# Re-ordered queues in the dense part: one output copy, one rounding and the last batch's layer sums

## The edit

In the three batches that have a successor, ScalarE copies output chunk 0 ahead of the high parts of z chunk 2, and chunks 1 and 2 after them. VectorE rounds theta chunk 3 (turns) ahead of the low cosines of chunks 1 and 2. In the last batch, the layer sums x2_sums stand closer together among the taps, with seven taps ahead of the last sum in place of thirteen; the value products move a little among the taps; ScalarE's last two sigmoids stand ahead of the last two high parts; and the last low gated part moves from GpSimd to the end of VectorE's queue.

```diff
--- before.py
+++ after.py
@@ -1112,13 +1112,15 @@
                     act.wait_ge(z_done, b * 2 * NC + 2 * c + i + 1)
                     nc.scalar.activation(chunk(z[i][0], c), t, ACT.Copy).then_inc(zh_done, 1)
 
-            def trigs(b, th):
+            def trigs(b, th, between=None):
                 c = th * CH
                 trig(b, c)
                 trig(b, c + 1)
                 high_z(b, c)
                 trig(b, c + 2)
                 high_z(b, c + 1)
+                if between:
+                    between()
                 high_z(b, c + 2)
 
             def high_u(b, th):
@@ -1149,8 +1151,8 @@
                     act.wait_ge(gv_done, b * U + i + 1)
                     nc.scalar.activation(half(uu[0], i), half(gatec, i), ACT.Copy).then_inc(gh_done, 1)
 
-            def copy_out(b, th):
-                for c in range(th * CH, (th + 1) * CH):
+            def copy_out(b, th, cs=range(CH)):
+                for c in (th * CH + n for n in cs):
                     act.wait_ge(out_ps, b * U + c + 1)
                     nc.scalar.activation(out_tile(c), bOut[c][:, 0:C], ACT.Copy).then_inc(o_done, 1)
 
@@ -1171,9 +1173,12 @@
                 high_of(0, 1)
                 sigmoid_of(0, 2)
                 high_of(0, 2)
-                for m in range(KT):
-                    sigmoid_of(1, m)
-                    high_of(1, m)
+                sigmoid_of(1, 0)
+                high_of(1, 0)
+                sigmoid_of(1, 1)
+                sigmoid_of(1, 2)
+                high_of(1, 1)
+                high_of(1, 2)
 
             def last_batch(b):
                 copy_out(b - 1, 1)
@@ -1213,8 +1218,8 @@
                     high_gated(b, 0)
                     high_x(b + 1, 1)
                     angle_tables()
-                    trigs(b + 1, 0)
-                    copy_out(b, 0)
+                    trigs(b + 1, 0, lambda: copy_out(b, 0, (0,)))
+                    copy_out(b, 0, (1, 2))
                     trigs(b + 1, 1)
                     sigmoid(b, 1)
                     high_gated(b, 1)
@@ -1712,37 +1717,42 @@
                 x2_sums(b, 0, (1,))
                 tap(0, 0, 2)
                 tap(0, 1, 1)
+                x2_sums(b, 0, (2,))
                 tap(0, 0, 3)
-                x2_sums(b, 0, (2,))
                 tap(0, 1, 2)
+                x2_sums(b, 1, (0,))
                 tap(0, 0, 4)
+                x2_sums(b, 1, (1,))
                 tap(0, 1, 3)
-                x2_sums(b, 1, (0,))
+                x2_sums(b, 1, (2,))
                 tap(0, 2, 1)
                 tap(0, 1, 4)
                 tap(0, 2, 2)
-                x2_sums(b, 1, (1,))
                 tap(1, 0, 1)
                 tap(0, 2, 3)
+                value(0, 0)
                 tap(1, 0, 2)
-                x2_sums(b, 1, (2,))
                 tap(0, 2, 4)
-                value(0, 0)
+                value(0, 1)
                 tap(1, 0, 3)
-                value(0, 1)
                 tap(1, 1, 1)
+                value(0, 2)
                 tap(1, 0, 4)
-                value(0, 2)
                 tap(1, 1, 2)
                 tap(1, 2, 1)
                 tap(1, 1, 3)
+                value(1, 0)
                 tap(1, 2, 2)
-                value(1, 0)
                 tap(1, 1, 4)
                 tap(1, 2, 3)
                 tap(1, 2, 4)
                 value(1, 1)
                 value(1, 2)
+                i = U - 1
+                dve.wait_ge(gl_done, b * U + i)
+                dve.wait_ge(gh_done, b * U + U)
+                nc.vector.tensor_tensor(half(uu[1], i), half(gatec, i), half(uu[0], i).bitcast(F32),
+                                        ALU.subtract).then_inc(gl_done, 1)
 
             def angles_and_taps(b):
                 for c in range(CH):
@@ -1751,9 +1761,10 @@
                 zs(b + 1, 1)
                 low_cos(b + 1, 0)
                 zs(b + 1, 2)
+                turns(b + 1, CH)
                 low_cos(b + 1, 1)
                 low_cos(b + 1, 2)
-                for c in range(CH, NC):
+                for c in range(CH + 1, NC):
                     turns(b + 1, c)
                 zs(b + 1, CH)
                 low_cos(b + 1, CH)
@@ -1898,10 +1909,10 @@
                 if more:
                     low_x(b + 1, (1,))
                     low_sin(b + 1)
-                low_gated(b, 1)
-
-            def low_gated(b, th):
-                for i in range(th * KT, (th + 1) * KT):
+                low_gated(b, 1, KT if more else KT - 1)
+
+            def low_gated(b, th, rows=KT):
+                for i in range(th * KT, th * KT + rows):
                     pool.wait_ge(gh_done, b * U + i + 1)
                     nc.gpsimd.tensor_tensor(half(uu[1], i), half(gatec, i), half(uu[0], i).bitcast(F32),
                                             ALU.subtract).then_inc(gl_done, 1)
```

## The computation

```python
def _moe_ref(x, w_theta, w_tok_r, w_tok_i, w_ch):
    theta = x @ w_theta
    zr, zi = x * np.cos(theta), x * np.sin(theta)
    y = np.einsum('ts,bsd->btd', w_tok_r, zr) + np.einsum('ts,bsd->btd', w_tok_i, zi)
    u = x + y
    return u + np.maximum(u @ w_ch, 0.0)

def _moe2_ref(x, w_val, conv_w, w_out):          # kernel = 5 taps
    xp = np.concatenate([np.zeros((B, 4, D)), x], axis=1)
    gate_pre = sum(conv_w[k][None, None, :] * xp[:, k:k + S, :] for k in range(5))
    gate = 1.0 / (1.0 + np.exp(-gate_pre))
    return (gate * (x @ w_val)) @ w_out
```

## Where the time went without the edit

| quantity | kernel before |
|---|---|
| median of 3 runs | 565.06 us |
| profiled execution, time / span | 566.51 us / 564.8 us |
| TensorE busy | 527.5 us, 93% of the span |
| VectorE / ScalarE / GpSimd busy | 397.5 / 355.5 / 236.3 us |
| mean granted TensorE clock | 0.985 of full |
| layer sum, last batch (L1653) | 0.54 to 0.56 us |
| tap, last batch (L1697) x24 | 821 ns mean |
| value product, last batch (L1705) x6 | 549 ns mean |
| last VectorE instruction starts | 554.51 us |
| last output copies (L1193) start | 558.42 us |

### Its profile

How to read it: one execution, slowest core, us unless ns; L and a number is a source line. 1 busy time by engine, 2 the same in 40 slices (tenths; PEclk the granted TensorE clock), 3 DMA queues, 4 the chain that set the end, 5 groups by cost and what they waited for, 6 DMA issues and landing times.

```text
span 564.8 us, 10157 instructions
## 1 busy us (share of the span) xinstructions
PE 527.5 (93%) x3738; PEld 487.4 (86%) x3738; DVE 397.5 (70%) x608; ACT 355.5 (63%) x584; POOL 236.3 (42%) x196
## 2 busy tenths in 40 slices
PE   1798899999999999999999999999999999999986
PEld 0367787887788888999999999999899999899985
DVE  4888799999899866788238983049971189940592
ACT  7997878888888875785237762246851168632243
POOL 1063080716254352862455722346440475323342
PEclk9899799999999999999999999999999999999988
DMA  9708939190918374010020010120100110101002
GB/s 232 186 3 314 232 138 229 59 245 12 249 37 214 99 181 139 3 42 1 1 80 6 1 42 1 44 84 2 42 1 1 63 62 0 43 1 42 1 1 89
DMA packets 63227, 45.46 MB, mean 80 GB/s; under 512 B 51152, under 2 KB 58064, under 8 KB 62928
## 3 DMA queue, kind: packets, MB, share of 16 engines
q1 hardware_dynamic: 63184, 44.91, 27.8%
HBM read 35.40 MB, written 9.44 MB: 79 GB/s over the span
## 4 chain that ended last, share of the span: by engine, by line
PE 65%; DVE 15%; issue 5%; ACT 4%; DVEq 0%; POOL 0%; ACTq 0%
PE bank L628 14%; PE bank L630 13%; PE bank L629 13%; PE bank L399 6%; DVE gate L1665 5%; PE bank L387 5%; PE bank L409 4%; PE bank L427 3%; PE bank L450 2%; PE bank L432 2%; DVE gate L1697 2%; PE bank L476 2%; DVE gate L1588 1%; PE bank L472 1%; DVE gate L1580 1%
## 5 line engine op out<-in xcount | busy, mean ns | idle before, releaser
L1646 DVE TENSOR_TENSOR x<-bank,xt 128x384 f32<-128x384 f32 x24 | 13.4, 557 | 92.2 <-PE bank L630 92.2
L1862 POOL TENSOR_TENSOR qq<-qq,ta 128x384 f32<-128x384 f32 x21 | 31.5, 1507 | 97.5 <-DMA qq<-q_dram 43.4
L1665 DVE SCALAR_TENSOR_TENSOR gate<-x,cw,gate 128x384 f32<-128x384 f32 x72 | 56.4, 841 | 0.0
L1889 POOL TENSOR_TENSOR ul<-x,uh 128x384 fp32r<-128x384 f32 x24 | 24.0, 1018 | 75.1 <-ACT uh L1127 75.1
L399 PEld LDWEIGHTS bank<-qt,kt 96*128 96x128 f32 x384 | 48.1, 194 | 6.6 <-issue 3.2
L399 PE MATMUL bank<-qt,kt 96*128 96x128 f32 x384 | 51.7, 281 | 1.4 <-issue 1.4
L628 PE MATMUL bank<-wtrh,zch 128*128 128x384 f32 x144 | 48.4, 336 | 0.7 <-DVE im L1582 0.6
L630 PE MATMUL bank<-wtrh,zcl 128*128 128x384 f32 x144 | 48.1, 334 | 0.0
L629 PE MATMUL bank<-wtrl,zch 128*128 128x384 f32 x144 | 48.1, 334 | 0.0
L629 PE MATMUL bank<-wtil,zsh 128*128 128x384 f32 x144 | 48.1, 334 | 0.0
L630 PE MATMUL bank<-wtih,zsl 128*128 128x384 f32 x144 | 48.1, 334 | 0.0
(11 more groups left out here) (192 smaller groups left out, 1675.1 us busy)
## 6 DMA issues: line engine op xcount, KB each, us to landing
kk<-k_dram SPq DMA_DIRECT2D x8, 576.0 KB, 5.4
qq<-q_dram SPq DMA_DIRECT2D x8, 576.0 KB, 7.3
vv<-v_dram SPq DMA_DIRECT2D x8, 576.0 KB, 6.4
x_dram<-gate SPq DMA_DIRECT2D x16, 288.0 KB, 4.5
xt<-x_dram SPq DMA_DIRECT2D x4, 1152.0 KB, 5.4
re<-a_re_dram SPq DMA_DIRECT2D x7, 576.0 KB, 4.0
im<-a_im_dram SPq DMA_DIRECT2D x7, 576.0 KB, 5.0
wtr<-w_tr_dram SPq DMA_DIRECT2D x1, 2304.0 KB, 9.3
```

The costliest lines, as they stand in the source:

```text
L1665: nc.vector.scalar_tensor_tensor(half(gatec, i), x2c[:, m, th * TH + n:th * TH + n + TH], cw[:, m, n:n + 1], half(gatec, i), ALU.mult, ALU ...
L1862: last = nc.gpsimd.tensor_tensor(qq[:, hs, 0, :], qq[:, hs, 0, :], one(ta, c), ALU.mult)
```

## A guess before measuring

The prediction took TensorE to bound the dense part: 565.06 us less 3.2 us of waits at the batch boundaries and 2.0 us in the last batch gives 559.9 us, range 558.2 to 562.2.

## Timing with the edit

Run time went down by 1.0%.

| | kernel before | changed kernel |
|---|---|---|
| median of 5 runs each, timed together | 566.12 us (564.96 to 566.7) | 559.58 us (559.18 to 560.14) |
| ratio to before, 95% interval | | 0.9897 (0.9884 to 0.991) |
| profiled execution, time / span | 566.51 / 564.8 us | 559.58 / 557.7 us |
| TensorE busy | 527.5 us (93%) | 522.6 us (94%) |
| VectorE / ScalarE / GpSimd busy | 397.5 / 355.5 / 236.3 us | 396.9 / 355.6 / 236.6 us |

Faster by 1.0%, as forecast, inside the range. The other engines do the same work; TensorE waits less and at other places. The last batch's projection is cut in four steps, and each may start only once the low gated parts it reads have landed: the third for the first half of the tokens, then the fourth, the fifth and the sixth for the second half.

The account below looks back on a forecast made before the run.

Parts of the forecast that it names:

- The copy fits into ScalarE's idle time: Batch boundaries: output copy, about 0.45 us, fits into ScalarE's 0.77 us idle for VectorE, so TensorE's 2.6 us wait goes.
- The two waits go together: Batch boundaries: TensorE needs the fourth chunk's rounding 0.9 us sooner, but it comes 1.8 us sooner, so its 0.6 us goes too.
- The size at the boundaries: Three batch boundaries: TensorE's waits for copy (2.6 us) and rounding (0.6 us) go, 3.2 us in all.
- The wait of 1.95 us in the last batch, for a low part of the layer output, goes: Last batch: the last layer sum comes sooner, so TensorE's 1.9 us wait for GpSimd's low part goes.
- The lower clock behind it: Last batch, behind the 1.9 us wait: clock at 0.57, 16 matmuls in 4 us instead of 25; another 1.4 us gained.
- The forecast's reason for the wait going: Last batch: six taps fewer before the last layer sum, 0.8 us each, bring it 4 us sooner.
- Not all arrives, because the projection needs the third gated low part: Last batch: low part 1.6 us earlier, TensorE idle 1.3 us by then; so 2 us counted of 3.3.
- its two reasons: Last batch: swapped sigmoids and the shared low part let VectorE's tail come some 1.5 us sooner.
- The way to the other side: Last batch bound by VectorE, TensorE's clock down over the projection's 54 matmuls, 8 us, about 568 us; slower given 0.02.

## Looking back

### Why the prediction was right

The median fell from 566.12 to 559.58 us, ratio 0.9897, where 559.9 us had been forecast from 565.06. By the ratio that is 5.8 us less (5.1 to 6.6), where 5.2 had been forecast; a second comparison of the same two kernels gave 0.9903, 5.5 us. The main cause is the three boundaries between batches, where TensorE, which bounds the kernel, waited for ScalarE's first output copy and then for VectorE's rounding of the fourth chunk of angles. With only these two moved ahead, the kernel takes 0.9922 of the time before (4.4 us less, interval 3.2 to 5.5), and its trace shows 1.4 us less at each boundary. With only the last batch reordered it takes 0.9975 (1.4 us less, interval 0.6 to 2.3). The two ratios multiply to 0.9897, that of the whole change.

**The copy fits into ScalarE's idle time: right.** At the boundary ahead of the last batch ScalarE waited 0.77 us for VectorE and the copy takes 0.47 us. The wait for it, 2.6 us in three batches, is gone.

**The two waits go together: right, and this is the step that carries the gain.** TensorE does nine matmuls between the copy and the rounding it needs next. With the copy moved alone it reached the second wait sooner and stood there until the same moment: the wait for the copy fell from 2.6 us to nothing, that for the rounding grew from 0.6 to 4.2 us, and the time stayed where it was (ratio 1.0003, 0.9991 to 1.0015). The list of waits of the kernel before says 2.6 and 0.6 us, yet the piece with 0.6 us decided whether the other 2.6 came out.

**The size at the boundaries: too small.** The forecast took 3.2 us, the sum of the two waits; the traces give 4.2 us. The term missing is what a wait costs beyond its idle time. TensorE in the kernel before, at the boundary ahead of the last batch:

```profile
481.49 0.34 PE L630 MATMUL bank<-wthh,zcl 128*128 128x384 f32 x1
482.70 0.45 PE L628 MATMUL bank<-wthh,zch 128*128 128x384 f32 x1 [0.87 <-ACT x L1155]
482.99 0.34 PE L629 MATMUL bank<-wthl,zch 128*128 128x384 f32 x1
483.17 0.34 PE L630 MATMUL bank<-wthh,zcl 128*128 128x384 f32 x1
...
484.21 0.34 PE L630 MATMUL bank<-wthh,zcl 128*128 128x384 f32 x1
484.62 0.41 PE L628 MATMUL bank<-wtrh,zch 128*128 128x384 f32 x1
```

Matmuls in flow start 0.17 us apart though each lasts 0.34 us. Around the wait for the copy two starts lie 1.21 us apart and the next two 0.29 us: 1.04 + 0.12 = 1.16 us lost, where the list says 0.87. The wait for the rounding isn't listed here at all, but 484.21 to 484.62 is 0.41 us, 0.24 us too long. Together 1.40 us, and the three boundaries gave back 1.40, 1.38 and 1.42 us.

**The wait of 1.95 us in the last batch, for a low part of the layer output, goes: right. The lower clock behind it was a term that another execution doesn't have.** The forecast took 1.9 us of wait and 1.4 us of matmuls at the lower level of the clock, 1.2 GHz where the granted clock of the window is 0.57 on average. Two kernels that keep the old last batch, the one with both boundary moves and the one with the copy alone, wait 1.95 and 1.98 us there and go on at 2.4 GHz. Their last batch, from the 3550th matmul of all (in its token mix) to the last, took 36.47 and 36.48 us, where the kernel before took 36.94. So the fall cost 0.46 us at the end: of the 1.6 us that the slow matmuls took longer (eleven, 0.32 us apart instead of 0.17), 1.1 us covered a wait that TensorE meets when it isn't slowed, for the third gated low part (0.85 us idle, 1.1 us by the starts around it). The forecast's reason for the wait going had a slip in it: six taps fewer at 0.8 us each are 4.8 us, not 4. The last layer sum started 3.6 us sooner (14.96 us behind the 3550th matmul, 18.60 before). The sum of the forecast didn't use either number. On the start of a kernel the Trainium skill (TensorE: Matmul & The Clock Gate, Part 1) says that the number of matmuls at the lower clock differs from run to run of the same kernel. The two traces of the changed kernel agree: in the first 100 us of one, 12 matmuls start at the lower clock, in those of the other 27.

**Not all arrives, because the projection needs the third gated low part: right, and this term was too small.** The forecast had TensorE idle 1.3 us for it; it idles 2.3 us. The low part came 1.3 us sooner (it ends 25.72 us behind the 3550th matmul, 27.05 before), where 1.6 us had been counted, and TensorE came sooner than counted, since a smaller wait of 0.33 us went as well. The last batch gave 1.0 us where the clock holds at 2.4 GHz in both (36.47 to 35.43 us), and 1.5 us against the trace of before; the forecast said 2.0.

**What bounds the last batch now is VectorE's queue as a whole, not the order within it.** With three more taps of the second half put behind the last product of the first half, the wait of 2.30 us shrank to 0.17 us, and 0.54 and 1.36 us came before the last two thirds of the projection; the batch took 35.38 us instead of 35.43. VectorE's timeline in that kernel:

```profile
542.92 3.09 DVE L1702 SCALAR_TENSOR_TENSOR gate<-x,cw,gate 128x384 f32<-128x384 f32 x4
545.92 0.55 DVE L1710 TENSOR_TENSOR gate<-bank,gate 128x384 f32<-128x384 f32 x1
```

And in the changed one:

```profile
542.88 3.09 DVE L1702 SCALAR_TENSOR_TENSOR gate<-x,cw,gate 128x384 f32<-128x384 f32 x4
545.88 0.55 DVE L1710 TENSOR_TENSOR gate<-bank,gate 128x384 f32<-128x384 f32 x1
```

The last taps and the value product behind them start within 0.04 us of each other: VectorE is busy without a gap up to there and its tail comes no sooner, whatever stands first. VectorE's last value product came 1.55 us sooner than before, counted from the 3550th matmul; 1.5 us had been estimated. But that is not the part that TensorE ends up waiting for. The fifth low part, the last one that delays it (by 0.3 us), ended only 0.69 us sooner (32.26 us behind the 3550th matmul, 32.95 before), and it ended at 32.26 as well with the swapped sigmoids and VectorE's low part taken out. So the estimate was right in its size and its two reasons moved only the sixth part (32.86 us, 34.58 before, 33.90 with both taken out), for which TensorE didn't wait.

**The way to the other side didn't happen in full.** The forecast named a clock that falls in the new gaps and stays down over 54 matmuls, 8 us. Behind the 2.3 us wait the clock held in both executions of the changed kernel and fell in two others (the last batch alone, and the kernel without the last two pieces), each time for 3.4 us, or 11 and 10 matmuls instead of 54. There it did cost something: their last batch took 36.74 and 36.55 us, where the changed kernel's took 35.43 and 35.46. The last batch alone was still faster in its timed runs.

So the total came out closer than its parts, and that is partly luck: 1.0 us too little at the boundaries, 0.5 to 1.0 us too much in the last batch. Of the 7.1 us between the spans of the two first traces, 2.1 belong to neither. They lie in the first stage, where the profiled execution of before had a stretch of 6.8 us at 1.2 GHz from 63.1 us on, which the changed kernel's had not. In eight traces with one and the same first stage the 2001st matmul, which stands ahead of all changed code, starts anywhere from 249.3 to 252.3 us: at 249.3 to 249.7 in the four without such a stretch between 50 and 75 us, at 250.4 and 251.0 in the two with 3.4 us of it, at 251.7 and 252.3 in the two with 6.8 us. What the two last pieces of the change (the early sigmoid and VectorE's low part) are worth stays open; the traces show no place where TensorE would have waited for them.

### What to carry to other kernels

Two waits of the engine that bounds the kernel, standing one behind the other, are one cost: price them together, and expect nothing from removing the first alone, however the list of waits splits them. Price a wait by the distance between the starts around it, less the distance in flow, since the listed idle time is counted from a modelled end and here missed a quarter of the cost. When a wait is followed by a stretch at lower clock, look whether the time lost there covers a wait behind it, and compare parts of two traces from a common matmul on, as the part ahead of it may differ by microseconds with the same code.

### What the runs showed of the hardware

Two equal waits of TensorE had different ends. Behind 1.95 to 1.98 us of idling in the last batch the clock fell to 1.2 GHz in one of three executions, for 3.4 us; behind 2.3 us it fell in two of four, for 3.4 us again. Among the kernels with the same wait TensorE had done the same matmuls, equally spaced, over the 15 us and more ahead of the wait.

VectorE's product of two tiles, a multiply with both inputs in SBUF, takes 0.55 us or 1.37 us, with the same shape. The long ones ran while GpSimd was at work, in this kernel and in the one before, six in each. VectorE in the changed kernel, where GpSimd computed two low parts from 475.22 to 477.67 us:

```profile
474.95 0.54 DVE L1593 TENSOR_TENSOR im<-im,xx 128x384 f32<-128x384 f32 x1
475.42 1.37 DVE L1593 TENSOR_TENSOR gate<-gate,xx 128x384 f32<-128x384 f32 x1
476.72 0.55 DVE L1585 TENSOR_SCALAR gate<-bank 128x384 f32<-128x384 f32 x1
```

The rounding, which reads PSUM, kept its 0.55 us. The Trainium skill (GPSIMD Engine Reference, Specifications) says that GpSimd shares its SBUF interfaces with VectorE and that VectorE's instructions with two SBUF inputs contend for them; the rows agree. The moved low cosines fit this too. In the changed kernel they begin at 477.77 us, behind GpSimd's work, and take 1.02 us for two; with the copy moved alone they begin at 480.38 us, while GpSimd works until 481.34, and take 1.84 us. An instruction that moves in a queue changes its price with what GpSimd does beside it.
